# Attention with five runs per pair on TensorE in place of seven

## The diff under test

The score blocks come in a new order and banks: blocks 0 to 2 share bank 6, which also takes the front product; the wide block 8 takes banks 2 and 3. A step of TensorE is now turn (9 blocks, the reciprocals among them), scores 3, 4, 0, 1, 5, 2, turn (16 blocks), scores 6, 8, 7, and V. ScalarE copies six of the seven turn groups and VectorE one, where it was five of eight and three. The first V block of the front is multiplied in two parts. VectorE keeps the front product of the pair before ahead of the maxima; the mixing comes one step later and stands ahead of the last maximum, and ScalarE's cast ahead of the last two exponentials. In the SyncE queue values are loaded one step later, the two weight matrices in separate steps, and the mixing factors after the first reciprocals. The diff without index helpers, queue and weight splitting:

```diff
--- before.py
+++ after.py
@@ -59,10 +59,22 @@
     return BLOCK * (j + 1)
 
 
-GROUPS = ((0, 1), (2, 3), (5,), (4,), (8,), (8,), (7,), (6,))
-IN_BACK_BANK, WITH_INVERSES = 4, 5
-GROUP_OF = (0, 0, 1, 1, 3, 2, 7, 6, 5)
-BY_ACT, BY_DVE = (0, 1, 2, 5, 7), (3, 4, 6)
+FIRST_SCORES, SCORES = (3, 0, 1, 2, 4, 5, 6, 8, 7), (3, 4, 0, 1, 5, 2, 6, 8, 7)
+FIRST_MAXIMA, MAXIMA = (3, 0, 1, 2, 4, 5, 8, 6, 7), (3, 4, 5, 0, 1, 2, 8, 6, 7)
+FIRST_EXPS, EXPS = (3, 2, 0, 1, 4, 5, 6, 8, 7), (3, 4, 5, 2, 0, 1, 6, 8, 7)
+SCORE_BANK = (6, 6, 6, 0, 1, 2, 0, 1, 2)
+SCORE_AT = (0, BLOCK, 3 * BLOCK, 0, 0, 0, 0, 0, 0)
+SWAPPED = (1, 1, 1, 1, 0, 0, 0, 1, 1, 0)
+
+
+GROUPS = (((3, 0), (3, 1), (5, 1), (5, 2)), ((4, 0), (4, 1), (4, 2), (5, 0)), ((8, 4),),
+          tuple((7, b) for b in range(4)), tuple((6, b) for b in range(4)),
+          ((0, 0), (1, 0), (2, 0), (2, 1)), tuple((8, b) for b in range(4)))
+TURNED_BANK = (4, 3, 5, 5, 4, 1, 7)
+THREES, FOURS, INVERSE, SEVENS, SIXES, SMALL, EIGHTS = range(7)
+FRONT = (THREES, FOURS, SMALL)
+GROUP_OF = (SMALL, SMALL, SMALL, THREES, FOURS, FOURS, SIXES, SEVENS, EIGHTS)
+BY_ACT = (THREES, FOURS, INVERSE, SIXES, SEVENS, EIGHTS)
 
 
 def program(nc, qT, kT, v, mu_k, mu_r, w_kr, w_v, w_t1, w_t2, w_c1, w_c2, const, out):
...
@@ -417,47 +429,56 @@
                     pe.wait_ge(k_in[0], 16)
                     pe.wait_ge(first_q, 2)
 
-                if j == 6 and pair:
-                    pe.wait_ge(pt_act, kept_by_act(*divmod(pair - 1, 2), WITH_INVERSES))
-                pe.wait_ge(exp_done, count(it, s, j) - (2 if j in (0, 1, 2, 8) else 3) + E_FREE)
-                w, bank = width(j), bank_of(s, j)
+                if j in (3, 4, 5) and pair:
+                    pe.wait_ge(exp_done, raised(*prior, {3: 6, 4: 7, 5: 8}[j]) + E_FREE)
+                elif j == 0 and pair > 1:
+                    pe.wait_ge(x_front_done, pair * 3 - 3 + XF_FREE)
+                elif j == 6:
+                    pe.wait_ge(exp_done, raised(it, s, 3) + E_FREE)
+                elif j == 8:
+                    pe.wait_ge(exp_done, raised(it, s, 5) + E_FREE)
+                    if pair:
+                        pe.wait_ge(pt_act, kept_by_act(*prior, FOURS))
+                elif j == 7:
+                    pe.wait_ge(exp_done, raised(it, s, 4) + E_FREE)
+                    if pair:
+                        pe.wait_ge(pt_dve, pair)
+                w, bank, at0 = width(j), SCORE_BANK[j], SCORE_AT[j]
                 for c, (lo, hi) in enumerate([(0, w)] if w <= 512 else [(0, w // 2), (w // 2, w)]):
-                    swapped = (j + c) % 2
+                    swapped = SWAPPED[j + c]
                     for h in range(2):
                         rows = slice(DH, P) if h != swapped else slice(0, DH)
-                        last = nc.tensor.matmul(PS[DH * h:DH * h + DH, bank + c, 0:hi - lo], QS[rows, s, j + c, :],
+                        last = nc.tensor.matmul(PS[DH * h:DH * h + DH, bank + c, at0:at0 + hi - lo], QS[rows, s, j + c, :],
                                                 KR[rows, s, swapped, lo:hi], start=True, stop=True)
                 last.then_inc(s_ready, 1)
 
             def turn(it, s, g):
 
                 pair = it * 2 + s
-                pe.wait_ge(exp_done, count(it, s, GROUPS[g][-1]) + 1 + E_FREE)
-                if g == WITH_INVERSES:
+                prior = divmod(pair - 1, 2)
+                if g == THREES:
+                    pe.wait_ge(exp_done, raised(it, s, 5 if pair else 8) + E_FREE)
+                    if pair:
+                        pe.wait_ge(pt_act, kept_by_act(*prior, SIXES))
+                elif g == FOURS:
+                    pe.wait_ge(exp_done, raised(it, s, 8) + E_FREE)
+                elif g == INVERSE:
                     pe.wait_ge(rinv_done, pair + 1)
+                    if pair:
+                        pe.wait_ge(pt_act, kept_by_act(*prior, SEVENS))
+                elif g == SEVENS:
+                    pe.wait_ge(exp_done, raised(it, s, 7) + E_FREE)
+                    pe.wait_ge(pt_act, kept_by_act(it, s, INVERSE))
+                elif g == SIXES:
+                    pe.wait_ge(pt_act, kept_by_act(it, s, THREES))
+                elif g == SMALL:
                     if pair < PAIRS - 1:
-                        pe.wait_ge(exp_done, count(*ahead(it, s, 1), 2) + 1 + E_FREE)
-                elif g == IN_BACK_BANK:
+                        pe.wait_ge(exp_done, raised(*ahead(it, s, 1), 4) + E_FREE)
+                else:
                     pe.wait_ge(x_back_done, pair + XB_FREE)
-                elif g == 0 and pair:
-                    pe.wait_ge(pt_dve, kept_by_dve(*divmod(pair - 1, 2), 6))
-                elif g == 1 and pair:
-                    pe.wait_ge(pt_act, kept_by_act(*divmod(pair - 1, 2), 7))
-                elif g in (2, 3):
-                    pe.wait_ge(pt_act, kept_by_act(it, s, g - 2))
-                elif g == 6:
-                    pe.wait_ge(pt_act, kept_by_act(it, s, 2))
-                elif g == 7:
-                    pe.wait_ge(pt_dve, kept_by_dve(it, s, 3))
-                if g < 2:
-                    blocks = [(j, b) for b in range(g + 1) for j in GROUPS[g]]
-                elif g == WITH_INVERSES:
-                    blocks = [(8, 4)]
-                else:
-                    blocks = [(GROUPS[g][0], b) for b in range(min(GROUPS[g][0] // 2 + 1, 4))]
-                for n, (j, b) in enumerate(blocks):
+                for n, (j, b) in enumerate(GROUPS[g]):
                     first = POFF[j] + P * b
-                    last = nc.tensor.matmul(PS[:, turned_bank_of(s, g), P * n:P * n + P], PR[:, first:first + P],
+                    last = nc.tensor.matmul(PS[:, TURNED_BANK[g], P * n:P * n + P], PR[:, first:first + P],
                                             IDF[:, :], is_transpose=True, start=True, stop=True)
                 last.then_inc(t_ready, 1)
 
@@ -467,13 +488,15 @@
                 pair = it * 2 + s
                 pe.wait_ge(v_in[s], it * 32 + 32)
                 pe.wait_ge(x_front_done, pair * 3 + XF_FREE)
-                pe.wait_ge(pt_act, kept_by_act(it, s, 2))
-                pe.wait_ge(pt_dve, kept_by_dve(it, s, 3))
-                for b in range(3):
-                    turned = PT[:, 6 * P * b:4 * P * b + 6 * P].rearrange("p (j h q) -> p j h q", h=2, q=BLOCK)
+                if pair < PAIRS - 1:
+                    pe.wait_ge(exp_done, raised(*ahead(it, s, 1), 1) + E_FREE)
+                pe.wait_ge(pt_act, kept_by_act(it, s, FOURS))
+                pe.wait_ge(pt_dve, pair + 1)
+                for b, first, step, n, at0 in ((0, 0, 1, 2, 0), (0, 2, 3, 4, P), (1, 3, 3, 4, P), (2, 10, 3, 2, 2 * P)):
+                    turned = PT[:, P * first:P * (first + step * n)].rearrange("p (j h q) -> p j h q", h=2 * step, q=BLOCK)
                     for h in range(2):
-                        last = nc.tensor.matmul(PS[DH * h:DH * h + DH, 6, P * b:3 * P], VB[:, s, b, DH * h:DH * h + DH],
-                                                turned[:, :, h, :], start=b == 0, stop=b == 2)
+                        last = nc.tensor.matmul(PS[DH * h:DH * h + DH, 6, at0:at0 + BLOCK * n], VB[:, s, b, DH * h:DH * h + DH],
+                                                turned[:, :, h, :], start=b == 0, stop=n == 2)
                 last.then_inc(pv_done, 1)
 
             def weigh_back(it, s):
...
@@ -481,8 +504,7 @@
 
                 pair = it * 2 + s
                 pe.wait_ge(x_back_done, pair + XB_FREE)
-                pe.wait_ge(pt_act, kept_by_act(it, s, 7))
-                pe.wait_ge(pt_dve, kept_by_dve(it, s, 6))
+                pe.wait_ge(pt_act, kept_by_act(it, s, EIGHTS))
                 for b in range(NCH):
                     first = P * (14 + 3 * b)
                     turned = PT[:, first:first + (3 * P if b < 4 else P)].rearrange("p (j h q) -> p j h q", h=2, q=BLOCK)
@@ -494,11 +516,14 @@
 
             def step(it, s, more):
 
-                for gs, js in (((0, 1), (0, 1, 2, 3)), ((2, 3, 4), (4, 5)), ((5, 6, 7), (6, 7, 8))):
-                    for g in gs:
-                        turn(it, s, g)
-                    for j in js if more else ():
-                        scores(*ahead(it, s, 1), j)
+                for g in (THREES, FOURS, INVERSE):
+                    turn(it, s, g)
+                for j in SCORES[0:6] if more else ():
+                    scores(*ahead(it, s, 1), j)
+                for g in (SEVENS, SIXES, SMALL, EIGHTS):
+                    turn(it, s, g)
+                for j in SCORES[6:9] if more else ():
+                    scores(*ahead(it, s, 1), j)
                 weigh_front(it, s)
                 weigh_back(it, s)
...
@@ -683,7 +708,7 @@
                 nc.vector.tensor_scalar(SUMG[:, s, 0:9], SUM[:, s, 0:9], 1e-9, 0.0, ALU.add, ALU.add,
                                         accum_out=SUMG[:, s, 9:10]).then_inc(guard_done, 1)
                 dve.wait_ge(guard_done, n)
-                dve.wait_ge(t_ready, 8 * n - 8 + T_FREE)
```

(158 more changed lines are left out.)

29 lines of the change are left out of this document (10 added, 19 removed).

## The computation

```python
def _attn_ref(q, k, v):                      # 4 batches, 8 heads, 576 positions, 64 wide
    scores = (1.0 / np.sqrt(D)) * np.matmul(q, k.transpose(0, 1, 3, 2))
    mask = block_i >= block_j                # blocks of 64
    scores = np.where(mask, scores, -1000000000.0)
    scores = scores - np.max(scores, axis=-1, keepdims=True)
    attn = np.exp(scores)
    attn = attn / (np.sum(attn, axis=-1, keepdims=True) + 1e-09)
    return np.matmul(attn, v)

def reference(...):
    x = _attn_ref(q, k, v)                   # -> (4, 576, 512)
    x = _moe_ref(x, ...)                     # r * (relu(xk @ w_k)**2 @ w_v), r = sigmoid(xr @ w_r)
    return _moe2_ref(x, ...)                 # u = x + relu(x^T w_tok1) w_tok2 ; u + relu(u @ w_ch1) @ w_ch2
```

## Where the time went without the edit

| | |
|---|---|
| time, median of 3 runs | 768.67 us (767.65 to 768.95) |
| the profiled execution's own time | 768.58 us |
| its span | 766.7 us |
| TensorE busy | 759.0 us, 99% of the span |
| VectorE busy | 333.2 us |
| ScalarE busy | 242.4 us |
| GpSimd busy | 208.8 us |
| TensorE, first block turned (pair 0) | 11.05 us after the start |
| TensorE, one pair, from its first turned block (105.35 us) to that of the next (114.51 us) | 9.16 us |
| ScalarE, the nine exponentials of a pair, 64 to 576 wide | 0.31 to 0.74 us each, means together 4.7 us |
| ScalarE, copies of turned blocks, 512 and 128 wide | 0.59 and 0.27 us each |
| ScalarE, the cast of one piece of the mixing | 0.51 us |
| first feed-forward matmul | 157.89 us after the start |

### Its profile

How to read it: one execution, slowest core, us unless ns; L and a number is a source line. 1 busy time by engine, 2 the same in 40 slices (tenths; PEclk the granted TensorE clock), 3 DMA queues, 4 the chain that set the end, 5 groups by cost and what they waited for, 6 DMA issues and landing times.

```text
span 766.7 us, 12726 instructions
## 1 busy us (share of the span) xinstructions
PE 759.0 (99%) x4650; PEld 630.2 (82%) x4650; DVE 333.2 (43%) x656; ACT 242.4 (32%) x616; POOL 208.8 (27%) x170
## 2 busy tenths in 40 slices
PE   8999999999999999999999999999999999999998
PEld 4666666698989889898989999888888888888898
DVE  5677788845545464554573314221230221222030
ACT  6777788833232323232205222200210120020020
POOL 1344455633434343444450197000000000000000
PEclk9999999999999999999999999999999999999999
DMA  7566666330000000000044000000000100100010
GB/s 230 194 194 194 207 197 195 127 110 0 1 0 0 0 0 0 0 0 0 0 164 165 1 0 2 0 1 27 27 0 0 55 0 0 55 0 0 0 56 29
DMA packets 26740, 42.78 MB, mean 56 GB/s; under 512 B 3664, under 2 KB 15952, under 8 KB 26192
## 3 DMA queue, kind: packets, MB, share of 16 engines
q1 hardware_dynamic: 26704, 42.29, 16.8%
HBM read 37.49 MB, written 4.79 MB: 55 GB/s over the span
## 4 chain that ended last, share of the span: by engine, by line
PE 95%; DMA 3%; SPq 0%; DVE 0%; issue 0%; ACT 0%; DVEq 0%; ACTq 0%
PE PS L400 78%; PE PS L460 6%; PE PS L428 6%; PE PS L475 2%; PE PS L490 2%; DMA SPREAD<-inverse 2%; DMA inverse<-PT 1%; PE PS L591 1%; DMA QR<-in_qT 1%; PE PS L594 0%; SPq L323 0%; DVE XU L722 0%; ACT PT L932 0%; DVE NMAX L675 0%; SPq L334 0%
## 5 line engine op out<-in xcount | busy, mean ns | idle before, releaser
L1026 ACT ACTIVATE HH<-PS 128x512 fp32r<-128x512 f32 (+1 forms) x60 | 33.3, 555 | 245.1 <-PE PS L400 245.1
L400 PE MATMUL PS<-UL,C_HI 128*128 128x512 f32 (+1 forms) x240 | 88.3, 368 | 0.0
L400 PE MATMUL PS<-UH,C_HI 128*128 128x512 f32 (+1 forms) x240 | 88.3, 368 | 0.0
L400 PE MATMUL PS<-UH,C_LO 128*128 128x512 f32 (+1 forms) x240 | 88.3, 368 | 0.0
L400 PE MATMUL PS<-HH,C_HI 128*128 128x512 f32 (+1 forms) x240 | 88.3, 368 | 0.0
L400 PE MATMUL PS<-HH,C_LO 128*128 128x512 f32 (+1 forms) x240 | 88.3, 368 | 0.0
L922 ACT ACTIVATE PR<-PS,NMAX 128x64 f32<-128x64 f32 (+2 forms) x144 | 74.9, 526 | 18.5 <-DVE NMAX L675 17.5
L884 DVE SCALAR_TENSOR_TENSOR HL_FRONT<-PS,HH 128x512 fp32r<-128x512 f32 (+1 forms) x50 | 31.9, 638 | 96.6 <-ACT HH L1026 96.6
L400 PE MATMUL PS<-HL_FRONT,C_HI 128*128 128x512 f32 (+1 forms) x200 | 73.6, 368 | 0.0
L675 DVE TENSOR_REDUCE NMAX<-PS 128x1 f32<-128x64 f32 (+2 forms) x144 | 64.3, 484 | 19.2 <-PE PS L428 18.6
L1036 POOL TENSOR_TENSOR XL<-RB,XH 128x384 fp32r<-128x384 f32 x48 | 51.0, 1080 | 73.0 <-ACT XH L943 73.0
(11 more groups left out here) (104 smaller groups left out, 1418.3 us busy)
## 6 DMA issues: line engine op xcount, KB each, us to landing
KR<-in_kT SPq DMA_DIRECT2D x15, 576.0 KB, 4.8
C_RAW<-in_w_c SPq DMA_DIRECT2D x2, 3072.0 KB, 10.7
QR<-in_qT SPq DMA_DIRECT2D x15, 320.0 KB, 4.9
SPREAD<-inverse SPq DMA_DIRECT2D x32, 144.0 KB, 3.0
VB<-in_v SPq DMA_DIRECT2D x16, 256.0 KB, 4.0
out<-XU SPq DMA_DIRECT2D x4, 1024.0 KB, 3.9
WKR_RAW<-in_w_kr SPq DMA_DIRECT2D x8, 384.0 KB, 4.3
WV_RAW<-in_w_v SPq DMA_DIRECT2D x8, 256.0 KB, 4.8
```

Of the source, the lines that this page charges most:

```text
L400: last = nc.tensor.matmul(o, a, b, start=start and i == 0, stop=stop and i == n - 1)
L1026: nc.scalar.activation(HH[:, f, 0:width], PS[:, f % 3, 0:width], ACT.Relu).then_inc(h_hi, 1)
```

## On the chip

The edit cost 1.1% of the run time.

The kernel after takes 776.6 us (773.3 to 780.1, four runs) for 768.6 before (767.7 to 769.0): 1.0107 times as long, 95% interval 1.0059 to 1.0155. The profiled execution took 775.3 us, its span is 773.5. Its runs lie 6.8 us apart, those of before in the same session 1.3 (in a later session eight runs of before lay 6.0 us apart).

A forecast was written before the change was run, and what follows sets the result against it. TensorE was taken to bound the stage, restarting every 9.16 us without a gap. Eight pairs at 0.35 us (2.8) plus six at about 0.15 (0.9) made 3.7 us less: predicted 765.1 us, range 762.3 to 768.6.

The forecast's parts named there:

- the first chain: Last maximum and exponential, delayed by cast and mixing, feed the reciprocals: a wait of 0.2 to 0.4 us in six or seven pairs.
- the gain of merging the runs: TensorE, each pair: one turn run and one score run less save about 0.40 us, 0.35 us net.
- the split V block: TensorE, each pair: splitting the first V block gives back an estimated 0.05 us.
- The prediction's slower case: Last maximum, exponential, reciprocals, turn, next scores loop beyond 9.16 us every pair: 772 us at 0.2 over; chance of slower 0.11.
- its wait for reciprocals: First pair: reciprocals ready at 13.3 us, TensorE could be there at 12.2; the wait eats that pair's gain.
- ScalarE's longer list of copies: ScalarE takes over copies: 7.9 us a pair, 8.4 with the second half's mixing cast, beside a period of 8.8.

## Review

### Why the prediction was wrong

**The main cause.** The change makes TensorE's own work per pair up to 0.34 us shorter, but it moves the turning of the reciprocals from the last turn run of a pair to the first. The chain last maxima, last exponentials, reciprocals, turn, next scores now closes in nearly every pair and is longer than TensorE's own work: a pair took 9.2 us without mixing and 9.4 to 9.7 with it, where TensorE alone needs 8.8 to 9.0. So pairs 2 to 8 gained nothing (64.85 us for 64.74), and pairs 10 to 14 lost 1.25 us. On top came three stretches: 3.2 us in pair 9, 1.1 us net from the start to the end of pair 1, and 1.1 us in pair 15. Together these are the 6.8 us by which the profiled spans differ.

A second chain, the reciprocals' small write to DRAM and the spread behind it, stands right behind the first. In the kernel after TensorE waited for it by name only once (0.5 us), but it binds once the first is shortened or once the reciprocals are turned later. With the maximum of block 6 ahead of that of block 8 and the mixing last the kernel took 773.4 us for the 776.6 of after (their intervals overlap). With the keys from pair 4 on loaded for 64 positions only, which makes the queue lighter and leaves the other keys as earlier pairs had them, it took 772.1; with both, 764.5. The kernel before, with the same lighter keys, took 769.3. So each eases 3 to 5 us, and the two together 12; with the keys light in all kernels, the first chain is worth 7.6 us. Lighter keys shorten the trip and also keep GpSimd's splitting of the weights from meeting the mixing. How much of their gain is the trip's isn't shown.

**Right: the gain of merging the runs.** I put it at 0.35 us a pair, from 0.40 us for a turn run and a score run less and 0.05 us for the split V block. Where nothing waited, in pairs 7 to 14 with both chains eased, a pair took 8.82 us for 9.16: 0.34 us. Pairs 1 to 6, which the program runs as a loop, took 8.92 to 9.02 us there, so in them it was 0.14 to 0.24 us, and why is open.

**The step that failed: the first chain, mis-sized.** The prediction named the chain last maximum, last exponential, reciprocals, turn, next scores, and counted a wait of 0.2 to 0.4 us in six or seven pairs with mixing, nothing elsewhere. It cost about 0.6 us in pairs with mixing (9.4 us for 8.8) and 0.2 to 0.3 us in the others (the first turn run took 1.33 to 1.44 us for 1.13). What I passed over is the order: scores come as 6, 8, 7, but VectorE takes 8 first (0.76 us), so three exponentials of 0.6 to 0.7 us start behind two maxima. Taking 6 first brought pairs 1 to 3 to 9.0, 8.9 and 9.0 us. The prediction's slower case (this loop at 0.2 us over 9.16 in every pair, 772 us) had the mechanism. That the kernel took 772.1 us with the trip kept short is in part luck: there the loop stood at 9.15 us in pairs 2 to 8 and 9.48 in pairs 10 to 14, 1.5 us over 9.16 in all, and the rest was lost at the start and the end.

**Missing: the trip through DRAM.** The prediction didn't count it. The write of 4.5 KB took 1.4 us (median) before and 3.5 after. In pairs 2 to 9 it is issued only 0.8 to 2.2 us after the last of 1.4 to 1.6 MB of loads. With 0.5 MB of them left out it took 1.3 us, issued 4 us behind them, and in pairs 10 to 14 of the kernel after it came over 4 us behind the loads and took 1.4 to 1.7 us. So it looks as if a long write keeps itself long: the loads wait for it in the queue, and the next write follows right behind them. No run tests this by itself. It is also needed earlier: scores 0 to 2 share bank 6 with the front product, which VectorE can't keep before the reciprocals are spread. Turning the reciprocals only behind the next scores made this plain: no wait for reciprocals, but ten for bank 6, and 780.0 us. With the first chain shortened, and VectorE no longer waiting for the trip of its own pair (the kernel then leaves out the division), it took 770.1 us, with waits for keys and values instead, since the loads stand behind the write's wait in the same queue. The bank alone is not the trouble, the queue is part of it.

**Missing: pair 9.** It took 12.39 us for 9.16, 3.2 us of the 6.8 by which the profiled spans differ. The weights land late, GpSimd splits them into high and low parts (from 93.28 us on) while VectorE does the first piece of mixing (2.6 us for 1.1), the reciprocals are late by that much, TensorE idles 1.8 us, and its granted clock then falls to 0.50 for over 3 us, in which sixteen blocks take 3.4 us for about 1.95. With the mixing behind the last maximum this pair took 9.03 us, but two later ones met GpSimd; with lighter keys it took 9.34. The Trainium skill, page "TensorE: Matmul & The Clock Gate", section "HAM oscillation — how this bites in real kernels", describes a kernel whose waits send the engine back to half rate, so that the work behind each begins slow. The trace agrees that half rate followed a wait (1.8 us, about 1.5 us lost behind it), but not that the work began slow: its first 1.2 us ran at a granted clock of 1.00.

**Mis-sized: start and end.** I charged the first pair with its wait for reciprocals, from a first turned block at 11.05 us. That block itself came at 14.24, because the first run now holds blocks 3 to 5 and waits, in pair 0, for block 8's exponential. Pairs 0 and 1 gave 2.1 us back, mostly waits that the kernel before had there. Pair 15 took 7.5 us for 6.4, with waits of 0.4 us each for reciprocals, a copy by ScalarE and one by VectorE. Together 2.2 us, of which the prediction had none.

**Not the cause.** ScalarE's longer list of copies: where pairs 7 to 14 took 8.82 us it still did the same copies. Lighter loads as such: they changed nothing in the kernel before.

What stays open: why runs of the kernel after lie 6.8 us apart. The half clock is not the main reason: the mean granted clock was 0.998 in the runs of 775.3 and 777.8 us and 1.000 in the slowest (780.1 us) and the fastest (773.3 us). Pair 9 hangs on when GpSimd's weights land, which can spread the runs, but the runs' own traces would be needed to say so.

### What to carry to other kernels

When a saturated engine's runs are merged, its saving is the easy part; list for every operand that now comes earlier the whole chain that makes it, in program order on each engine, and its length beside the new period. A small transfer that others wait for should not be issued just behind bulk loads in the same queue: the time it takes where it stands now (1.4 us here) does not tell what it takes where it is going to stand (3.5 us). If two chains are both near the period, ease them together before judging either.

### What the runs showed of the hardware

A granted clock of 0.50 came after an idle stretch of only 1.8 us, and not at once: it began to fall 1.2 us into the next work, and stayed at 0.50 for over 3 us. It doesn't follow such a wait every time: in four traces TensorE waited 2.1 us in the same place at the start, and the half clock came in two of them and not in the other two (the kernel after is one of these). The 4.5 KB write took 1.3 us with quiet DMA engines (2% busy) and up to 6.8 us behind loads of 1.4 to 1.6 MB. VectorE's operation with two inputs in SBUF took 0.62 us alone and 1.49 to 2.07 us beside GpSimd's.
